# Router dot products on VectorE, decay factors on q and v in place, and another order of first loads

## What was changed

The router's transposes and products are taken out of the attention for all chunks but the last; 32 VectorE instructions in the MLP blocks 0 to 8 of the next chunk take their place, each a product and sum of one token tile with one expert vector, which a broadcast load has spread over the partitions. The rest of the router moves to blocks 9 to 12. The decay factors go onto q (also for the scores) and onto v, both in place on GpSimd; five of the eight multiplications of a chunk are done in the MLP before it; the mask becomes 0 or 1 with one constant factor per head. Loads, buffers and PSUM banks follow.

```diff
-    RANK_AT = 5
-    NORM_AT, CHOOSE_AT, GATE_AT, PLACE_AT, SCATTER_AT = 1, 2, 3, RANK_AT + 1, RANK_AT + 2
+    LOGITS_AT = {0: 2, 8: 2}
+    LOGITS_AT.update({f: 4 for f in range(1, 8)})
+    NORM_AT, CHOOSE_AT, RANK_AT, GATE_AT, PLACE_AT, SCATTER_AT = 9, 10, 10, 11, 12, 12
...
@@ SyncE @@
             def load_qk(c, hp):
-                if not (isinstance(u, int) and u < 2):
+                if isinstance(u, int) and 2 <= u < 6:
                     sp.wait_ge(s_A, due(s_A, u - 1))
-                if not (isinstance(u, int) and u < 6):
-                    sp.wait_ge(s_qs, due(s_qs, u - 5))
+                elif not (isinstance(u, int) and u < 2):
+                    sp.wait_ge(s_Yi, due(s_Yi, u - 5))
...
+            sp.dma_start(C[:, :MASKS], consts[:, :MASKS]).then_inc(s_masks, 16)
             load_qk(0, 0)
-            sp.dma_start(C[:, :MASKS], consts[:, :MASKS]).then_inc(s_masks, 16)
...
+            sp.wait_ge(s_en, due(s_en, 1))
+            sp.dma_start(en_rows[0:E - 1, :], emb_sb[0:E - 1, :]).then_inc(s_en_st, 16)
+            sp.wait_ge(s_en_st, due(s_en_st, 16))
...
+            sp.dma_start(EN[:, :], en_rows[0:E - 1, :].rearrange("e d -> (e d)").partition_broadcast(P))
...
-                for hp in range(HP):
-                    load_qk(c, hp)
-                    load_v(c, hp)
-                    if not is_last(c):
-                        load_k(c, hp)
+                for hp in range(HP):
+                    if hp < 2:
+                        load_qk(c, hp + 2)
+                    elif following:
+                        load_qk(c + 1, hp - 2)
+                    if hp == 0:
+                        load_v(c, 3)
+                    elif following:
+                        load_v(c + 1, hp % 3)
+                    if hp < 2 and following:
+                        load_k(c, hp + 2)
+                    elif following and with_k:
+                        load_k(c + 1, hp - 2)
@@ TensorE @@
             def scores(c, hp):
-                pe.wait_ge(s_qk_ld[hp % 2], due(s_qk_ld[hp % 2], 16 * (2 * c + hp // 2 + 1)))
+                pe.wait_ge(s_qs, due(s_qs, u + 1))
...
             def to_state(c, hp, dst):
-                pe.wait_ge(s_ks, due(s_ks, u + 1))
+                pe.wait_ge(s_vs, due(s_vs, u + 1))
...
                     scores(c, hp)
-                    if hp < 2:
-                        router_transpose(router_c, 2 * hp)
                     from_state(c, hp)
                     if not is_last(c):
                         pe.wait_ge(s_S, due(s_S, 4 * c + hp))
                         to_state(c, hp, SU_ps)
-                    if hp < 2:
-                        router_logits(router_c, 2 * hp)
-                        router_transpose(router_c, 2 * hp + 1)
                     values(c, hp)
-                    if hp < 2:
-                        router_logits(router_c, 2 * hp + 1)
@@ VectorE @@
-                    ve.tensor_tensor(Am, A_ps, m, ALU.mult).then_inc(s_m, 1)
+                    for hh in range(2):
+                        ins = ve.scalar_tensor_tensor(Am[:, hh], A_ps[:, hh], chunk_growth(2 * hp + hh),
+                                                      causal.unsqueeze(1).broadcast_to([P, B, P]), ALU.mult, ALU.mult)
...
+            def dots(c, first, count):
+                for n in range(first, first + count):
+                    j, e = n // E, n % E
+                    dve.wait_ge(s_lg, due(s_lg, B * E * c + max(n - 1, 0)))
+                    ve.scalar_tensor_tensor(dot_out[n % 2], xrow[j][:, 0:DM], 1.0, EN[:, e * DM:(e + 1) * DM] if e < E - 1 else EN_ps,
+                                            ALU.mult, ALU.mult, accum_out=L2[:, j, e:e + 1]).then_inc(s_lg, 1)
@@ GpSimd @@
             def attention(c):
-                for hp in range(1, HP):
-                    query_decay(c, hp)
-                    if not is_last(c):
-                        key_decay(c, hp)
+                query_decay(c, 2)
+                value_decay(c, 3)
+                query_decay(c, 3)
+            EARLY = {3: (query_decay, 0), 5: (value_decay, 0), 6: (query_decay, 1), 8: (value_decay, 1), 11: (value_decay, 2)}
...
-                    if first and f in SU_AT and SU_AT[f] + 1 < HP:
-                        key_decay(0, SU_AT[f] + 1)
+                    if f in EARLY and following is not None:
+                        step, hp = EARLY[f]
+                        step(following, hp)
...
-            key_decay(0, 0)
+            for hp in range(HP):
+                query_decay(0, hp)
+                value_decay(0, hp)
@@ ScalarE: the four squares of a chunk go from the attention to MLP blocks 0 to 3; the four copies of the transposed tiles are gone @@
@@ the filler rows of the expert table are copied from DRAM (pad_rows) and no longer from SBUF (padrow) @@
```

More of the change, by code:

```diff
@@ L44, in constants @@
     gap = i[None, :] - i[:, None]
-    cols["mask"] = np.stack([np.where(gap >= 0, scale * x ** np.maximum(gap, 0), 0.0) for x in gamma], 1)
     rows_gamma = np.stack([np.repeat(gamma[2 * hp:2 * hp + 2], D) for hp in range(HP)], 1)
     cols["qdecay"] = scale * rows_gamma[:, :, None] ** (i + 1.0)[None, None, :]
+    cols["causal"] = (gap >= 0).astype(np.float64)
+    cols["vdecay"] = gamma[None, :] ** (P - 1.0 - i)[:, None]
     cols["ident"] = np.eye(P)
@@ L65, in constants, with chunk_growth, build @@
     return np.concatenate(parts, 1).astype(np.float32), where
-def build(nc, g, where, qk, kv, w_mlp, alpha, emb, tau, w_exp, consts, table, out):
+def chunk_growth(h):
+    return float((1.0 - 2.0 ** (-5.0 - h)) ** -P)
+def build(nc, g, where, qk, kv, w_mlp, alpha, emb, tau, w_exp, consts, pad_rows, en_rows, table, out):
     f32, f32r, i32 = mybir.dt.float32, mybir.dt.float32r, mybir.dt.int32
@@ L96, in const @@
         return ap
-    MASKS = where["qdecay"][0]
-    mask, qdecay, ident, upper, ones = (const(n) for n in ("mask", "qdecay", "ident", "upper", "ones"))
-    kdecay, gchunk, token0, rev, base, anew = (const(n) for n in ("kdecay", "gchunk", "token", "rev", "base", "anew"))
+    MASKS = where["ident"][0]
+    qdecay, causal, vdecay, ident, upper, ones = (const(n) for n in ("qdecay", "causal", "vdecay", "ident", "upper", "ones"))
+    gchunk, token0, rev, base, anew = (const(n) for n in ("gchunk", "token", "rev", "base", "anew"))
     W = sb("weights_split", 2 * KC * F * 2, f32r)
@@ L147, in build @@
     eh_lo = [X[:, 4 * DM + i * 2 * F2 + F2:4 * DM + (i + 1) * 2 * F2] for i in range(2)]
-    A = sb("attention", 16 * TB, f32)
+    A = sb("attention", 13 * TB, f32)
     at = [0]
@@ L155, in part, with by_batch, v_sb @@
         return A[:, at[0] - n:at[0]]
+    def by_batch(x):
+        return x.rearrange("p (b c) -> p b c", b=B)
     qk_sb = [part(2 * TB) for _ in range(2)]
[L158 to L161, removed]
+    qT, kT = ([by_batch(x[:, i * TB:(i + 1) * TB]) for x in qk_sb] for i in range(2))
+    k_sb = [by_batch(part(TB)) for _ in range(2)]
+    v_slot = [by_batch(part(TB)) for _ in range(3)]
     Am = part(2 * TB).rearrange("p (h b c) -> p h b c", h=2, b=B)
     St = part(HP * B * D).rearrange("p (h b c) -> p h b c", h=HP, b=B)
-    assert at[0] == 16 * TB == 4 * CH
-    raw = [A[:, i * CH:(i + 1) * CH] for i in range(4)]
+    assert at[0] == 13 * TB
+    dot_out = [A[:, (9 + i) * TB:(10 + i) * TB] for i in range(2)]
+    EN = sb("en_all", (E - 1) * DM, f32)
+    v_first = by_batch(EN[:, 0:TB])
+    relu = EN[:, 0:F2]
+    raw = [A[:, i * CH:(i + 1) * CH] for i in range(3)] + [EN[:, F2:F2 + CH]]
+    assert F2 + CH <= (E - 1) * DM
+    def v_sb(c, hp):
+        return v_first if isinstance(c, int) and c == 0 and hp == 3 else v_slot[hp % 3]
     R = sb("rows", 4 * ROW, f32)
@@ L204, in build @@
     cnt, ntile, t_end, t_off = (small(n, E) for n in ("cnt", "ntile", "t_end", "t_off"))
-    assert where["qdecay"][0] == H * P and TILES * E <= H * P and E * NT <= HP * P
-    over = C[:, H * P:H * P + E * NT].rearrange("p (e t) -> p e t", e=E)
-    past = C[:, 0:TILES * E].rearrange("p (t e) -> p t e", t=TILES)
+    assert where["qdecay"][0] == 0 and E * NT <= 256 and TILES * E <= 256 and 512 <= HP * P
+    over = C[:, 0:E * NT].rearrange("p (e t) -> p e t", e=E)
+    past = C[:, 256:256 + TILES * E].rearrange("p (t e) -> p t e", t=TILES)
     row_f, nx, acc = (small(n, TILES) for n in ("row_f", "nx", "acc"))
@@ L214, in build @@
     tab = sb("tile_table", 128, i32)
-    bank = [nc.alloc_psum_tensor(f"bank{i}", [P, 512], f32) for i in range(6)]
-    pair = nc.alloc_psum_tensor("bank67", [P, 1024], f32)
+    bank = [nc.alloc_psum_tensor(f"bank{i}", [P, 512], f32) for i in range(4)]
+    pair = nc.alloc_psum_tensor("bank45", [P, 1024], f32)
     bank += [pair[:, 0:512], pair[:, 512:1024]]
+    bank += [nc.alloc_psum_tensor(f"bank{i}", [P, 512], f32) for i in (6, 7)]
     def b3(i, cols=P):
@@ L264, in build @@
     s_sc = [sem(f"sc{i}") for i in range(4)]
```

(113 more changed lines are left out.)

123 lines of the change are left out of this document (53 added, 70 removed).

## The program it belongs to

```python
# q, k, v: (B 4, H 8, S 768, D 64); gamma = 1 - 2 ** (-5 - arange(H)); scale = D ** -0.5
for t in range(S):
    state = gamma * state + einsum('bhd,bhe->bhde', k[:, :, t], v[:, :, t])
    y[:, :, t] = scale * einsum('bhd,bhde->bhe', q[:, :, t], state)
x = y as (3072 tokens, 512)
h = x @ w_in                                   # 512 x 2048
x = (maximum(h, 0) + alpha * minimum(h, 0)) @ w_out
xn = x / (norm(x) + 1e-6); en = expert_emb / (norm(expert_emb) + 1e-6)   # 8 x 512
logits = xn @ en.T / tau                       # 8 per token
expert_idx = argmax(logits); gate_w = softmax(logits)[expert_idx]
for e in range(8):
    out[mask] = gate_w[mask] * (maximum(x[mask] @ w1[e], 0) @ w2[e])     # 512 x 1024, 1024 x 512
```

## Baseline

| what | value |
|---|---|
| profiled execution, its time and its span | 1053.86 us, 1052.1 us |
| median of three runs | 1054.22 us |
| PE busy, share of the span | 996.7 us, 95% |
| DVE busy, share | 441.1 us, 42% |
| ACT busy, POOL busy | 264.4 us, 224.0 us |
| chain that ended last, shares | PE 85%, DVE 5%, issue 4%, DMA 2% |
| 122 to 142 us of the span (attention of chunk 1 and its router) | PE busy 20.00 of 20.00 us, DVE 8.53, POOL 6.82, DMA share 0.45 |
| 142 to 234 us (MLP of chunk 1) | PE busy 91.54 of 92.00 us, DVE 36.99, POOL 24.61, DMA share 0.07 |
| 12 matmuls of `hidden` or of `down`, in the chain | 2.72 us |
| DVE L786, L791 (leaky ReLU), mean | 749 ns, 692 ns |
| ACT L1101, POOL L1304 (split of g), mean | 622 ns, 1292 ns |
| DVE L767 (the mask, 1024 columns), mean | 1225 ns |
| PE at L593 waiting for POOL L1304, all in the MLP of chunk 0 | 3.9 us in 4 waits |
| first matmul (L475) starts at | 4.16 us |

### Profiler output for the unedited kernel

One profiled execution on the slowest core, in us unless ns is written; L12 is line 12 of the kernel. 1 busy time (PEld: TensorE's weight loads), 2 busy tenths in 40 slices (PEclk: granted clock), 3 DMA queues, 4 the chain that ended last, 5 costly groups with the idle time before them and its releaser, 6 DMA issues.

```text
span 1052.1 us, 16781 instructions
## 1 busy us (share of the span) xinstructions
PE 996.7 (95%) x5660; PEld 823.7 (78%) x5661; DVE 441.1 (42%) x720; ACT 264.4 (25%) x416; POOL 224.0 (21%) x192
## 2 busy tenths in 40 slices
PE   6999999999999999999999999639999999999995
PEld 5777888888888888888887888528888888888884
DVE  4545464235423453346223632763274252424541
ACT  2222211122111211131113111513263332524531
POOL 2223222322331233222321123420011000001000
PEclk9999999999999999999999999769999999999997
DMA  8332130113010400040002400166137151333310
GB/s 305 126 101 90 45 98 1 40 39 122 0 40 0 159 0 30 10 140 2 21 20 71 161 20 21 41 192 269 41 123 284 40 194 41 119 120 129 122 41 30
DMA packets 26960, 90.63 MB, mean 86 GB/s; under 512 B 3928, under 2 KB 3928, under 8 KB 22818
## 3 DMA queue, kind: packets, MB, share of 16 engines
q1 hardware_dynamic: 18162, 68.98, 18.5%
q0 software_dynamic: 4576, 13.40, 3.3%
q10 hardware_dynamic: 4176, 7.63, 2.7%
HBM read 75.03 MB, written 15.76 MB: 86 GB/s over the span
## 4 chain that ended last, share of the span: by engine, by line
PE 85%; DVE 5%; issue 4%; DMA 2%; POOL 1%; ACT 1%; SPq 1%; ACTq 0%; DVEq 0%; POOLq 0%
PE bank L593 22%; PE bank L584 22%; PE bank L698 14%; PE bank L674 14%; PE bank L475 2%; PE bank L685 2%; PE bank L514 2%; PE bank L560 2%; PE bank L492 2%; PE bank L658 1%; PE bank L543 1%; DVE constants L962 1%; DVE scratch L786 1%; PE bank L502 1%; DVE scratch L791 1%
## 5 line engine op out<-in xcount | busy, mean ns | idle before, releaser
L593 PE MATMUL bank<-weights_split,activations_split 128*128 128x512 f32 x1152 | 279.0, 391 | 6.7 <-POOL activations_split L1304 3.9
L584 PE MATMUL bank<-activations_split,weights_split 128*128 128x512 f32 x1152 | 278.1, 391 | 0.2 <-DVE activations_split L756 0.2
L593 PEld LDWEIGHTS bank<-weights_split,activations_split 128*128 128x128 f32 x1152 | 215.0, 188 | 57.8 <-DVE activations_split L797 7.2
L584 PEld LDWEIGHTS bank<-activations_split,weights_split 128*128 128x128 f32 x1152 | 215.0, 188 | 46.2 <-issue 1.0
L1304 POOL TENSOR_TENSOR activations_split<-scratch,activations_split 128x512 fp32r<-128x512 f32 x84 | 108.5, 1292 | 345.0 <-ACT activations_split L1101 345.0
L786 DVE TENSOR_SCALAR scratch<-bank,alpha 128x512 f32<-128x512 f32 x96 | 71.9, 749 | 236.4 <-PE bank L584 236.4
L1101 ACT CAST activations_split<-scratch 128x512 fp32r<-128x512 f32 x96 | 59.8, 622 | 441.8 <-DVE scratch L791 441.8
L674 PE MATMUL bank<-weights_split,activations_split 128*128 x648 | 156.8, 398 | 1.8 <-DVE activations_split L1009 1.8
L698 PE MATMUL bank<-weights_split,activations_split 128*128 x648 | 156.1, 397 | 2.2 <-DVE activations_split L1040 2.2
L674 PEld LDWEIGHTS bank<-weights_split,activations_split 128*128 128x128 f32 x648 | 121.4, 191 | 26.7 <-issue 2.2
L698 PEld LDWEIGHTS bank<-weights_split,activations_split 128*128 128x128 f32 x648 | 120.8, 190 | 26.9 <-issue 2.4
(11 more groups left out here) (129 smaller groups left out, 655.7 us busy)
## 6 DMA issues: line engine op xcount, KB each, us to landing
attention<-in_w_exp SPq DMA_DIRECT2D x32, 1024.0 KB, 5.1
attention<-in_qk SPq DMA_DIRECT2D x24, 512.0 KB, 3.4
attention<-in_kv SPq DMA_DIRECT2D x44, 256.0 KB, 3.9
rows<-in_w_mlp SPq DMA_DIRECT2D x14, 512.0 KB, 3.3
rows<-expert_rows ACTq DMA_DIRECT2D x27, 257.0 KB, 2.8
expert_rows<-padrow SPq DMA_DIRECT2D x4, 257.0 KB, 5.6
scratch<-in_w_mlp SPq DMA_DIRECT2D x2, 512.0 KB, 7.0
rows<-expert_rows SPq DMA_DIRECT2D x3, 257.0 KB, 3.6
```

The lines of the kernel that those rows point to most:

```text
L584: last = mm(H_ps[f % 2][:, :], win(a, kc, f), x[:, kc, :], start=(k == 0), stop=(k == 3 * KC - 1))
L593: last = mm(bank[j][:, :], x[f % 2][:, j * P:(j + 1) * P], wout(a, f), start=(f == 0 and n == 0), stop=(f == FB - 1 and n == 2))
```

## Timing with the edit

The edit saved 2.3% of the run time.

The changed kernel takes 1030.19 us (median of four runs, 1027.44 to 1031.7) against 1054.47 us of the kernel before (median of four), a ratio of 0.9769 with a 95% interval of 0.9744 to 0.9795. The profiled executions have spans of 1052.1 us before and 1030.0 us after, so 22.1 us of difference can be placed in the traces.

What follows compares the result with a forecast made beforehand. TensorE was taken to bound the kernel where the change acts, busy 20.00 of 20.00 us in one attention with the router. Sum: 1054 - 30 + 5 - 4 + 2 + 2 = 1029 us, range 1020 to 1040 us.

Steps and rivals of the forecast that it cites:

- The size of what is removed, 30 us: Attentions: taking router transposes and logits of five chunks off TensorE saves 30 of 34.5 us, about 6 us per attention.
- 5 us given back at the head pairs: Attentions: tight q loads and decays at head pairs 2 and 3 add 1 us per attention, 5 us in all.
- Where the 5 us are lost: Attention: pair 2's q load waits for pair 0's state product, ready at 6.9 against 7.2 us; pair 3 as tight.
- The dots: MLP blocks: four dots of 0.69 us plus 1.44 us ReLU, 4.2 us of VectorE, hide in 2 x 2.72 us.
- The rival of the forecast, a block that outgrows 5.44 us: Five MLPs: SBUF contention grows eight blocks each to 6.3 us, 34 us in all, about 1063 us; chance of slower 0.05.
- The start, +2 us: Kernel start: first scores wait for a 1.3 us decay and the later q load, adding about 2 us.
- The MLP of chunk 0, -4 us: MLP of chunk 0: TensorE's waits for GpSimd, 3.9 us, disappear.
- The expert vectors, +2 us: Before attention 1: preparing the expert vectors adds about 2 us.

## Looking back

### Why the prediction was right, and where its steps were not

The main cause of the gain is TensorE time in the attention. Transposes and logits of the router stood on TensorE, in a stage where it was busy for 20.00 of 20.00 us, and went to VectorE, into a stage where TensorE stays busy and VectorE had room. Putting TensorE work of the same size back on idle data, with the router still on VectorE, brought the time to 1056.15 us, 1.0005 times that of the kernel before: the whole gain gone.

**The size of what is removed, 30 us, and 5 us given back at the head pairs: right.** The five attentions shrank from 102.68 to 77.14 us, 25.5 us against the 25 us of the forecast. With the work put back they took 102.8 us again. It cost 25.5 us of span while it covered 4.6 us of waits, which again makes 30 us. What the decay factors on q and v bring by themselves no run shows; the 4.6 us are waits of the scores for a loaded and decayed q, which the kernel before did not have.

**Where the 5 us are lost: right in kind, one pair off.** The forecast named the load of q and k of head pair 2, which now has to wait for the product of pair 0 that reads the state, and called pair 3 as tight. It is pair 3 that waits, 1.3 us in the attention of chunk 1 (4.6 us in all in four attentions): its load took 4.59 us, not the 3.4 us of the median, and the decay 1.27 us. The median landing time that the forecast used was too short for a stretch in which k and v are loaded too (the DMA share is 0.64 in the attention of chunk 2).

**The dots (the router's 32 product-and-sum instructions per chunk on VectorE) hide in the MLP: right, with little room.** The four MLPs in the middle took 355.44 us before and 355.35 us after, though VectorE works 64.35 instead of 36.99 us in one. The forecast put 4.2 us of VectorE into a block of 5.44 us and let it be stretched somewhat. It is stretched more: in the seven blocks with four dots VectorE is busy for 37.11 of 38.10 us, 5.3 us a block, because in each block one or two dots take 0.8 to 1.1 us longer behind GpSimd. With every dot done twice the kernel took 1100.01 us, and TensorE waited 53.3 us at `down`. The rival of the forecast, a block that outgrows 5.44 us, is real, and the kernel stands just before it.

**The start, +2 us: mis-sized, it is about +5 us, and 1.4 us more in the MLP behind it.** The forecast counted the decay ahead of the first scores and their later q load, and they do start 3.14 us later (7.30 instead of 4.16 us); it passed over the move of weight slab 1. Most of the cost lies in that load, now issued behind the loads of the last head pair: it lands at 21.4 us, ScalarE waits for it in program order, and the copies and masks of the attention stand behind. TensorE waits 4.39 us for the last mask, its granted clock falls to 0.50 in that wait, and the first 24 matmuls of the MLP take 7.16 us instead of 5.74 us. With only that load put back in its old place the kernel took 1025.0 us (0.9708 times the kernel before, against 0.9769 for the changed kernel), and the first `down` started at 29.83 us, against 35.31 us and, before the change, 29.36 us. TensorE went over to its higher rate at different points of the first attention from one execution to the next, so what the late scores cost by themselves, between 0.5 and 2.6 us, stays open.

**The MLP of chunk 0, -4 us: wrong, the waits stay.** The forecast took the profile at its word, that TensorE waited there for GpSimd, and counted the waits as gone. They are 3.9 us before and after. GpSimd was only the last link: VectorE stands 15.7 us (15.6 us before the change) at the copies of the first states, each for a product that TensorE does after `down`, while the next block's ReLU could run. With only those copies one block later the 3.9 us vanish and the kernel takes 1025.73 us; the MLP of chunk 0 then takes 93.28 us, 5.0 us less than the 98.3 us that it takes at full clock with the copies in their old place.

**The expert vectors, +2 us: about half a microsecond.** TensorE spends 0.97 us on the product that spreads the eighth vector, and the broadcast load of the other seven held nothing up that a row shows. From the first `down` to the attention of chunk 1 it takes 92.36 us, against 91.78 us before the change.

**The end, not forecast: -3 us.** From the first product of the expert stage to its first `down` it takes 16.9 us instead of 19.1 us. The filler rows of the table are now copied from DRAM and land in 4.6 instead of 5.6 us (medians), and the second tile's rows are loaded behind them: in the kernel before, the chain that ended last goes through such a copy (6.49 us) and that load (4.05 us) to TensorE, in the changed kernel it stays on TensorE there. Both stretches run in part at a lower granted clock (0.57 from 710 to 714 us before, 0.68 from 680 to 690 us after), and no run took the copies alone, so this cause is argued and not shown.

So the sum was 1029 us and the result 1030.19 us, but part of that is luck: start, first MLP and expert vectors came out 6.5 us dearer than the zero they added up to, and the end, not forecast, 3 us cheaper. The term that carries the forecast, TensorE time in the attention less the waits there, was right to about half a microsecond.

### What to carry to other kernels

Work taken off an engine that is full in a stage pays nearly its whole time, if the engine that takes it over has room in each single block: count block by block, since a VectorE that was 56% busy over the span was 97% busy in the blocks that mattered here. When an engine works in program order, one load issued late holds back everything behind it, also what needs no such data; so the issue order of first loads has to follow the order in which each engine asks for them. A releaser in a list of waits is the last link of a row of engines: follow the engine's own idle time back until some engine stands at a wait that it need not have taken yet.

### What the runs showed of the hardware

A dot with both inputs in SBUF takes 0.68 us alone, and up to 1.78 us beside GpSimd. The timeline of VectorE in the MLP of chunk 1 of the changed kernel, and that of GpSimd in the same microseconds:

```profile
162.58 0.69 DVE L865 SCALAR_TENSOR_TENSOR attention<-rows,en_all 128x512 f32<-128x512 f32 x1
...
163.19 1.77 DVE L865 SCALAR_TENSOR_TENSOR attention<-rows,en_all 128x512 f32<-128x512 f32 x1
...
164.90 1.77 DVE L865 SCALAR_TENSOR_TENSOR attention<-rows,en_all 128x512 f32<-128x512 f32 x1
...
168.59 0.68 DVE L865 SCALAR_TENSOR_TENSOR attention<-rows,bank 128x512 f32<-128x512 f32 x1
```

```profile
162.79 1.62 POOL L1315 TENSOR_TENSOR activations_split<-scratch,activations_split 128x512 fp32r<-128x512 f32 x1 [3.92 <-ACT activations_split L1122]
164.37 1.74 POOL L1298 TENSOR_TENSOR attention<-attention,constants 128x512 f32<-128x512 f32 x1
...
168.79 1.29 POOL L1315 TENSOR_TENSOR activations_split<-scratch,activations_split 128x512 fp32r<-128x512 f32 x1 [2.68 <-ACT activations_split L1122]
```

The two do not share, they take turns. GpSimd starts at 162.79 us while a dot runs, and takes 1.62 instead of 1.29 us. The dot of 163.19 us ends 0.55 us after GpSimd's instruction does (164.41 us), the dot of 164.90 us ends 0.56 us after GpSimd's next one (166.11 us). The Trainium skill states this in "SBUF — State Buffer", section "Who interferes with whom": "A DVE instruction with two SBUF inputs contends with a GpSimd instruction that reads SBUF", and one of them blocks for the other's whole instruction; the trace agrees, with 1.09 us of blocking for a dot and 0.33 us for GpSimd.

The same section says that a VectorE instruction with at most one SBUF input, outside the two-port modes, does not contend. In the next block a dot whose second input lies in PSUM runs from 168.59 us, and GpSimd, which starts at 168.79 us beside it, takes its usual 1.29 us, as the last row above shows. The trace agrees beyond this place: all 20 such dots of the changed kernel have a GpSimd split start beside them, and all take 0.68 us. All dots of one kind, min, median and max in ns:

```profile
L865 DVE SCALAR_TENSOR_TENSOR attention<-rows,en_all x140: 679/684/1780, 149.2 to 605.9; 128x512 f32<-128x512 f32 x140
...
L865 DVE SCALAR_TENSOR_TENSOR attention<-rows,bank x20: 679/681/683, 157.4 to 606.5; 128x512 f32<-128x512 f32 x20
```

A wait of TensorE can cost time after its end. In the first attention of the changed kernel the granted clock fell to 0.50 in a wait of 4.39 us, and the 24 matmuls behind it took 7.16 instead of 5.74 us.
